# Four edits in the first block of a windowed-mix and ELU-MLP kernel: unread matmuls, later weight splits, smaller GpSimd products, another order of pair 7

## The diff under test

TensorE issues ten pairs of matmuls into acc[0] and acc[1], which nothing reads, before its first wait for g_hi. In block 0 the splits of the weights move one pair later (the high halves from pairs 0 to 4 to pairs 1 to 5, the low halves from pairs 1, 2, 3, 4 and 6 to pairs 2 to 6), and the pairs that are low first are 0, 6 and 7 where they were 0 and 4 to 7. ScalarE's copies of block 1's x move from behind pair 6 to behind pair 7, and TensorE runs the second products of pair 7 ahead of block 1's first products of pair 0. GpSimd's products for block 2 are cut by taps as well as by tiles, into eight instructions where there were four.

```diff
+    FEWER = PAIRS // 2 - 2
-        SPLIT_AT = {0: ("out", 1), 1: ("in", 2), 2: ("out", 2), 3: ("in", 3), 4: ("out", 3)}
-        LOW_AT = {m + 1 if m < PAIRS // 2 else m + 2: part for m, part in SPLIT_AT.items()}
+        SPLIT_AT = {1: ("out", 1), 2: ("in", 2), 3: ("out", 2), 4: ("in", 3), 5: ("out", 3)}
+        LOW_AT = {m + 1: part for m, part in SPLIT_AT.items()}
...
-        def low_first(m):
-            return m == 0 or m >= PAIRS // 2
+        def low_first(b, m):
+            return m == 0 or m >= (PAIRS - 2 if b.first else PAIRS // 2)
...
-            return {6: (0, PIECES)} if b.first else ...
+            return {7: (0, PIECES)} if b.first else ...
...
+        UNREAD = 10
...
+            def products_in_pieces(q):
+                for t in range(TILES):
+                    for taps in ((0, BANK_TAPS), (BANK_TAPS, kernel)):
+                        done = nc.gpsimd.tensor_tensor(prod_of(t, t + 1)[:, taps[0]:taps[1]], taps_of(q, t, t + 1, taps),
+                                                       weights_of(q, t, t + 1, taps), ALU.mult)
+                done.then_inc(s_prod, 1)
...
-                    for t in range(TILES):
-                        products(q, t, t + 1, last=(t == TILES - 1))
+                    products_in_pieces(q)
...
+            def unread_products(times):
+                for _ in range(times):
+                    for h, rows in enumerate(HALVES):
+                        pe.matmul(acc[h], win_hi[rows, 0, chunk(0)], xt[rows, 0, 0, :], start=True, stop=True)
...
                 if m == 0 and b.first:
+                    unread_products(UNREAD)
                     pe.wait_ge(s_ghi, 2)
...
-                    elif b.has_next:
+                    if n == PAIRS and b.first:
+                        second_products(b, m)
+                    if n == PAIRS and b.has_next:
                         pe.wait_ge(s_split, b.count(CHUNKS, CHUNKS - 2))
                         half_products(1 - q, 0, range(PASSES), copied=b)
                     if b.first and m % 2 == 0:
                         pe.wait_ge(s_wlo, SPLITS.index(("out", m // 2)) + 1)
-                    second_products(b, m)
+                    if not (n == PAIRS and b.first):
+                        second_products(b, m)
```

More of the change, by code:

```diff
@@ L224, in ems @@
         def ems(b, m):
-            return b.count(EMS, sum(1 if low_first(k) else 2 for k in range(m)))
+            return b.count(EMS, (0 if b.first else FEWER) + sum(1 if low_first(b, k) else 2 for k in range(m)))
         def lows(b, m):
-            return b.count(LOWS, sum(1 for k in range(m) if low_first(k)))
+            return b.count(LOWS, (0 if b.first else -FEWER) + sum(1 for k in range(m) if low_first(b, k)))
         def place(b, f):
-            return b.count(CHUNKS, (f ^ 1 if low_first(f // 2) else f) + 1)
-        def low_first(m):
-            return m == 0 or m >= PAIRS // 2
+            return b.count(CHUNKS, (f ^ 1 if low_first(b, f // 2) else f) + 1)
+        def low_first(b, m):
+            return m == 0 or m >= (PAIRS - 2 if b.first else PAIRS // 2)
         def softs(b, k):
@@ L248, in copies_at @@
         def copies_at(b):
-            return {6: (0, PIECES)} if b.first else {5: (0, PIECES)} if number(b) == 1 else {4: (0, 1), 5: (1, PIECES)}
+            return {7: (0, PIECES)} if b.first else {5: (0, PIECES)} if number(b) == 1 else {4: (0, 1), 5: (1, PIECES)}
         LAST_ROW = {t: BLOCKS * STEPS - n for t, n in {2: 3, 0: 2, 3: 1, 1: 0}.items()}
@@ L532, in _ @@
             pool.wait_ge(s_add, ADDS)
-            for t in range(TILES):
[L534 to L537, removed]
+            products_in_pieces(1)
             def cleared(n):
@@ L681, in less_one @@
             def less_one(b, f):
-                act.wait_ge(s_exp, b.count(CHUNKS, f + 1 if not low_first(f // 2) else f + 2))
+                act.wait_ge(s_exp, b.count(CHUNKS, f + 1 if not low_first(b, f // 2) else f + 2))
                 nc.scalar.activation(em[:, f % 2, :], em[:, f % 2, :], ACT.Copy, bias=-1.0).then_inc(s_em, 1)
@@ L697, in body @@
                     exponential(b, one)
-                    if low_first(m):
+                    if low_first(b, m):
                         exponential_of_low(b, two)
```

## The computation

```python
w = softmax(weight_gen)                                    # over the 7 taps, per token and head
x = einsum('bshk,bskhg->bshg', w, windows_of(x, 7))        # 16384 x 192
h = x @ w_in                                               # 192 -> 2048
g = np.where(h > 0, h, np.exp(np.minimum(h, 0)) - 1)       # ELU
out = g @ w_out                                            # 2048 -> 192
```

## The kernel as it stood

| quantity | before |
|---|---|
| median of 3 runs, us | 1152.71 (1152.22 to 1152.93) |
| the profiled execution's own time, us | 1151.96 |
| its span in the trace, us | 1150.2 |
| TensorE matmul (PE) busy, us | 1126.9 (98%) |
| TensorE weight load (PEld) busy, us | 1031.2 (90%) |
| VectorE (DVE) busy, us | 921.6 (80%) |
| ScalarE (ACT) busy, us | 885.1 (77%) |
| GpSimd (POOL) busy, us | 807.4 (70%) |

### Profiler output for the unedited kernel

The page is one execution under the profiler, slowest core; times in us unless marked ns, Lnnn a source line. Parts: engine busy times, 40 slices in busy tenths (PEclk is TensorE's granted clock), DMA queues, the critical chain, the costliest instruction groups (busy, mean ns, idle before and its releaser), DMA issues.

```text
span 1150.2 us, 32110 instructions
## 1 busy us (share of the span) xinstructions
PE 1126.9 (98%) x12848; PEld 1031.2 (90%) x12848; DVE 921.6 (80%) x1463; ACT 885.1 (77%) x1517; POOL 807.4 (70%) x368
## 2 busy tenths in 40 slices
PE   4999999999999999999999999999999999999998
PEld 3788999999999999999999999999999999999997
DVE  7887878787877878878888787878778888787776
ACT  5677878777787777777777777777787777777775
POOL 8988766678666688666787666786666887667410
PEclk9999999999999999999999999999999999999999
DMA  7232123332123221133321133221222211331100
GB/s 226 79 94 73 51 67 93 93 93 66 38 83 93 93 88 58 41 93 93 93 72 53 61 93 93 93 66 41 80 93 93 92 62 33 93 93 55 56 15 15
DMA packets 60759, 88.04 MB, mean 77 GB/s; under 512 B 7208, under 2 KB 40484, under 8 KB 60704
## 3 DMA queue, kind: packets, MB, share of 16 engines
q1 hardware_dynamic: 60704, 87.43, 24.9%
HBM read 62.63 MB, written 24.77 MB: 76 GB/s over the span
## 4 chain that ended last, share of the span: by engine, by line
PE 93%; DVE 4%; ACT 1%; POOL 1%; issue 0%; DMA 0%; DVEq 0%
PE acc L930 48%; PE slot L915 45%; DVE g_lo L843 1%; POOL xt_lo L510 1%; DVE slot L837 1%; DVE slot L831 0%; POOL prod L481 0%; ACT em L679 0%; DVE em L826 0%; ACT em L674 0%; ACT g_hi L691 0%; DMA wg<-in_weight_gen_dram 0%; ACT em L684 0%; DVE wout L790 0%; DVE acc L760 0%
## 5 line engine op out<-in xcount | busy, mean ns | idle before, releaser
L930 PE MATMUL acc<-wout,g_hi 64*128 64x384 f32 x4096 | 545.9, 343 | 4.3 <-ACT g_hi L691 4.1
L930 PE MATMUL acc<-wout,g_lo 64*128 64x192 f32 x4096 | 375.6, 260 | 0.8 <-DVE g_lo L843 0.4
L930 PEld LDWEIGHTS acc<-wout,g_lo 64*128 64x128 f32 x4096 | 372.8, 184 | 3.8 <-DVE g_lo L843 2.7
L930 PEld LDWEIGHTS acc<-wout,g_hi 64*128 64x128 f32 x4096 | 333.3, 187 | 23.6 <-issue 2.7
L843 DVE TENSOR_TENSOR g_lo<-slot,g_hi 128x512 fp32r<-128x512 f32 x512 | 343.9, 688 | 4.9
L691 ACT ACTIVATE g_hi<-slot 128x512 fp32r<-128x512 f32 x512 | 305.2, 596 | 52.9 <-DVE slot L837 26.6
L674 ACT ACTIVATE em<-slot 128x512 f32<-128x512 f32 x352 | 209.1, 594 | 150.5 <-PE slot L915 150.4
L837 DVE SCALAR_TENSOR_TENSOR slot<-em,slot 128x512 f32<-128x512 f32 x352 | 245.0, 696 | 89.7 <-ACT em L684 89.6
L510 POOL TENSOR_TENSOR xt_lo<-x_raw,xt 128x512 fp32r<-128x512 f32 x93 | 118.7, 1290 | 280.1 <-ACT xt L667 280.1
L471 POOL TENSOR_TENSOR prod<-xwin,probs 128x5376 f32<-128x5376 f32 (+2 forms) x34 | 297.5, 8754 | 5.6 <-POOL probs L466 5.0
L684 ACT ACTIVATE em<-em 128x512 f32<-128x512 f32 x352 | 222.7, 633 | 11.2
(11 more groups left out here) (56 smaller groups left out, 406.3 us busy)
## 6 DMA issues: line engine op xcount, KB each, us to landing
xwin<-in_x_dram SPq DMA_DIRECT2D x29, 960.0 KB, 5.6
x_raw<-turned_dram SPq DMA_DIRECT2D x186, 128.0 KB, 2.6
out_dram<-outs SPq DMA_DIRECT2D x32, 384.0 KB, 2.6
turned_dram<-turned SPq DMA_DIRECT2D x124, 96.0 KB, 4.2
wg<-in_weight_gen_dram SPq DMA_DIRECT2D x32, 112.0 KB, 2.5
xwin<-in_x_dram SPq DMA_DIRECT2D x2, 768.0 KB, 4.1
win_raw<-in_moe_w_in_dram SPq DMA_DIRECT2D x24, 64.0 KB, 3.3
wout_raw<-in_moe_w_out_dram SPq DMA_DIRECT2D x4, 384.0 KB, 4.7
```

Of the source, the lines that this page charges most:

```text
L930: last = pe.matmul(acc[t][:, cols], g[rows, f % GBUFS, chunk(t)], wout[rows, f, 0:cols.stop - cols.start], start=(f == 0 and g is g_hi and ...
```

## On the chip

Run time stayed within half a per cent, up by 0.34%.

The changed kernel is slower: 1155.89 us (median of 10 runs, 1154.26 to 1157.13) against 1152.23 us (10 runs, 1150.66 to 1152.93). The ratio is 1.0034, with a 95% interval of 1.0024 to 1.0044: a small loss, but clear of the noise.

What follows compares the result with a forecast made beforehand. After the opening the kernel was taken as bound by TensorE, busy for 98% of the span, with slack only in block 0. TensorE's lateness gave 1152.7 + 1.3 = 1154.0 us, range 1150.6 to 1156.3.

Steps and rivals of the forecast that it cites:

- the half clock of the opening: Block 0's opening: TensorE at half clock from about 24.6 to 31.3 us; unread products filling about 2.4 us keep it up.
- TensorE's first wait for g_hi: Opening of block 0: TensorE's first wait starts at 21.24 us and is followed by a stretch at half clock.
- the first products of pair 2: Block 0: with the clock held up they come forward by about 3.3 us, the block's end by less.
- ScalarE would be free for pair 2: Block 0: ScalarE is free for pair 2 only near 29.9 us, 1.7 us before it is in the kernel before.
- pair 7's last g_hi: End of block 0: moved splits and two pairs in ScalarE form balance the engines, giving 59.1 us instead of 61.1 us.
- the copies would start at 59.1 us: End of block 0: the three copies of block 1's x start at 59.1 instead of 56.4 us.
- block 1's first products end at 63.7 us: Start of block 1: after first copy (0.6 us) and GpSimd's low parts (3.8 us), third pass ends at 63.7, not 61.5 us.
- an ELU of pair 0 that too little work of TensorE covers: Block 1's pair 0: some 5 us of ELU, covered only by next first products (2.1 us), no longer pair 7's second products (2.3 us).
- TensorE comes out 1 to 2 us late: Turn from block 0 to block 1: the new order gives back the gain; net loss entered as 1.3 us.
- GpSimd's eight instructions lie off the path: GpSimd's products for block 2, now eight instructions, were claimed to lie off the path; no time was put on them.

## Review

### Why the prediction was right in direction and too small in size

The prediction was 1154.0 us, 1.3 us slower, with a range from 1150.6 to 1156.3 us; 1155.89 us was measured, 3.66 us over the kernel before.

The main cause of the slowdown is the pair of edits at the end of block 0: ScalarE's copies of block 1's x go behind pair 7, and pair 7's second products run ahead of block 1's first products. With both undone the changed kernel took 1151.24 us, 1.1 us under the kernel before; alone on the kernel before they made it 1158.53 us, 6.5 us slower. Each of them suffices: with only the order undone 1154.31 us, with only the copies undone 1155.16 us were measured. In both, as in the changed kernel, block 1's first products end between 63.7 and 64.0 us instead of at 61.5 us, and VectorE has nothing to do for about 4 us (3.8 to 4.5 us).

The prediction said that the half clock of the opening would not come back. Right: the granted clock stays at 1.00 where it was 0.50. It put the start of TensorE's first wait for g_hi at 21.24 us, which is the start of VectorE's work on the first chunk; the wait starts near 22.25 us. Nothing hung on that, as the unread products (2.46 us) then filled it whole. It let the full clock bring the first products of pair 2 forward by 3.3 us. They end at 29.07 us where they ended at 31.50 us: 2.4 us.

It said that ScalarE would be free for pair 2 near 29.9 us and pair 7's last g_hi would end at 59.1 us. Measured: 29.73 and 58.92 us. It took the unread products to be worth 1.7 us of that. Wrong: without them the kernel took 1156.00 us, the same, and pair 7's last g_hi ended at 59.57 us, 0.65 us later, of which about 0.45 us was a later opening of that execution. From pair 5 on block 0 was paced by GpSimd's mix of block 1 and by a weight split behind it, and the lead that the clock gives is mostly swallowed there. The chain of waits of the changed kernel runs on GpSimd from 19 to 44 us. What the front of block 0 gains at its end comes from the rest of the change; how it divides between the later splits and the other form of two pairs was not run apart. That the estimate of 59.1 us came out so close is therefore in part luck: the unread products gave about 0.2 us of it and not 1.7 us, and the other edits gave the rest.

It said that the copies would start at 59.1 us and block 1's first products end at 63.7 us. Measured: 58.82 and 63.84 us. So the mechanism, late first products of block 1 and an ELU of pair 0 that too little work of TensorE covers, was right.

The step that failed is the last one, "TensorE comes out 1 to 2 us late", taken as the whole loss and put into the sum as 1.3 us. Pair 0's g_lo was 2.15 us late, just beyond that. And the step left out what the wait does to the clock: behind waits of 1.19 and 0.59 us in block 1's pair 0 the clock fell to 0.50 near 71 us, and the work from the end of the second wait to the second pass of pair 2's first products, which took 2.17 us before, took 3.74 us, 1.6 us more. Lateness of 2.15 us and 1.6 us at half clock give 3.7 us, the difference of the spans. With only the order put back the g_lo came just as late (67.63 us), the clock stayed at 1.00 behind it, and the kernel took 1154.31 us, 2.0 us over the kernel before, which is about the lateness alone. (The intervals of these two kernels overlap, so how the loss divides is read from the traces.) The prediction used just this effect for the opening and did not ask where the new wait would bring it back.

That GpSimd's eight instructions lie off the path held in the changed kernel, where GpSimd idles 2.97 us before the low parts of x. It does not hold once the end of block 0 is put back: there the low parts begin right behind the products for block 2, which take 12.13 us in eight instructions and took 10.84 us in four. What the eight cost there was not run apart.

### What to carry to other kernels

In a software pipeline the engine in the middle is fed by the next stage's first products: running a stage's last products ahead of them, or making their input later, saves no work and drains the pipeline once. Before an early gain is counted, follow it to the next point where another engine hands over (here the turn of block 1's mix), because a lead that is not shared by that engine ends there. And price each new wait of TensorE twice: for its length, and for the stretch at half clock that may follow it (here 1.6 us behind waits of 1.19 and 0.59 us).

### What the runs showed of the hardware

The clock fell after rather short waits and not after others of the same size. It fell behind waits of 1.19 and 0.59 us in the changed kernel, behind one of 2.12 us for the copies where the order alone was undone, and behind one of 2.51 us in the opening without the unread products; it did not fall behind the waits of 0.51 and 1.40 us for the g_hi of pairs 6 and 7 in the changed kernel. Filling that wait of 1.40 us changed nothing in the later fall. One and the same wait went both ways: behind TensorE's wait of about 1.8 us for a low half of w_in, near 46 us, the granted clock from 48 to 50 us was 1.00 in the changed kernel (1.79 us) and with only the copies put back (1.77 us), but 0.50 with both edits at the end of block 0 undone (1.78 us) and with only the order undone (1.79 us). The length of a wait alone did not decide. Behind the two waits of about 1.2 and 0.6 us in block 1's pair 0 the clock fell in all five traces that have them.

A weight split on VectorE (two inputs in SBUF, 128x768) took 2.04 us at 44.74 us in the changed kernel and 0.94 us at 46.48 us without the unread products. GpSimd's first product for block 2 had started at 44.42 us and took 1.54 us; the split ended 0.86 us after GpSimd's second product had begun at 45.92 us, and that second product took 1.92 us, where the shortest of the eight took 1.20 us. Without the unread products the split began just as GpSimd's first product ended (its second began at 46.56 us). This looks as if the longer split had waited for the GpSimd instruction in flight. The Trainium skill, "SBUF — State Buffer", section "Who interferes with whom", says that a VectorE instruction with two SBUF inputs and a GpSimd instruction that reads SBUF exclude each other for the length of the one that started first; the times here agree with that, but no run isolated it.
